# The state update of a delta-rule attention, one product per head instead of one per pair of heads

## What was changed

Step KU computed a pair of heads at once: 128 weight columns (two heads, 64 each) against 96 moving columns (two heads, 48 each). That gives four blocks, of which VectorE reads two, head 2i in rows 0 to 63 and head 2i+1 in rows 64 to 127; the two cross blocks were never read. Now each head has its own product, 64 weight columns against 48 moving columns, and the outputs go in turn to rows 0 to 63 and rows 64 to 127 of the same bank, at the places where VectorE reads. The cross blocks are not written. A unit has 24 such matmuls where it had 12.

```diff
                     for i in range(PAIRS):
                         for n, (w, x) in enumerate(((kc_hi, U_hi), (kc_hi, U_lo), (kc_lo, U_hi))):
-                            mm = nc.tensor.matmul(psC[:, 2 * D * i:2 * D * (i + 1)], w[:, t, 2 * i:2 * i + 2, :].rearrange("p h d -> p (h d)"),
-                                                  x[:, 2 * i:2 * i + 2, :].rearrange("p h d -> p (h d)"), start=(n == 0), stop=(n == 2))
+                            for j in range(2):
+                                h = 2 * i + j
+                                mm = nc.tensor.matmul(psC[j * DP:(j + 1) * DP, D * h:D * (h + 1)], w[:, t, h, :], x[:, h, :],
+                                                      start=(n == 0), stop=(n == 2), skip_group_check=True)
                 mm.then_inc(s_cmm, 1)
```

## The program it belongs to

```python
k_n = k / (np.linalg.norm(k, axis=-1, keepdims=True) + 1e-06)
for t in range(S):
    kt, vt, bt = (k_n[:, :, t], v[:, :, t], beta[:, :, t, None])
    y[:, :, t] = np.einsum('bhd,bhde->bhe', q[:, :, t], state)
    v_old = np.einsum('bhde,bhd->bhe', state, kt)
    state = state + bt[:, :, :, None] * np.einsum('bhd,bhe->bhde', kt, vt - v_old)
...
x = (silu(norm(y) @ w_gate) * (norm(y) @ w_val)) @ w_out
h = x @ w_in
return (h * np.tanh(np.log1p(np.exp(h)))) @ w_out2
```

## Where the time went without the edit

| what | value |
|---|---|
| time, median of 3 runs | 1137.21 us (1135.53 to 1137.49) |
| the profiled execution | 1135.02 us, span 1133.2 us |
| granted TensorE clock, mean | 0.992 of full speed |
| TensorE matmul busy | 1070.7 us, 94% of the span, 15964 matmuls |
| TensorE weight load busy | 830.1 us |
| VectorE, ScalarE, GpSimd busy | 553.4, 629.7, 457.7 us |
| KU (L1203), three groups of 96 matmuls of 128x96 | 14.1 us each, 206 ns for one |
| one matmul of U1 (L1178), 128x48 f16 | 185 ns |
| one f32 transpose of xn (L1210), 128x128 | 276 ns |

### Profiler output for the unedited kernel

The page is one execution under the profiler, slowest core; times in us unless marked ns, Lnnn a source line. Parts: engine busy times, 40 slices in busy tenths (PEclk is TensorE's granted clock), DMA queues, the critical chain, the costliest instruction groups (busy, mean ns, idle before and its releaser), DMA issues.

```text
span 1133.2 us, 36364 instructions
## 1 busy us (share of the span) xinstructions
PE 1070.7 (94%) x15964; PEld 830.1 (73%) x15964; DVE 553.4 (49%) x1021; ACT 629.7 (56%) x1217; POOL 457.7 (40%) x315
## 2 busy tenths in 40 slices
PE   1577999999999999999999999999999999999998
PEld 0346999999999999999999999974444444444443
DVE  5887666666666666666666653354122222212111
ACT  4576777777777777777766765464232333333322
POOL 2777666666666666666666662000000000000000
PEclk9979999999999999999999999999999999999999
DMA  3340111011011101111111000250000001010000
GB/s 118 118 112 24 30 29 33 25 39 33 26 31 38 30 25 37 31 31 31 31 31 31 17 17 10 101 174 28 28 29 28 29 1 56 1 56 1 29 1 28
DMA packets 40332, 44.47 MB, mean 39 GB/s; under 512 B 6000, under 2 KB 34288, under 8 KB 39792
## 3 DMA queue, kind: packets, MB, share of 16 engines
q1 hardware_dynamic: 40176, 42.15, 12.4%
HBM read 32.70 MB, written 9.44 MB: 37 GB/s over the span
## 4 chain that ended last, share of the span: by engine, by line
PE 90%; POOL 4%; DVE 2%; issue 2%; ACT 1%; DMA 0%; SPq 0%; ACTq 0%; DVEq 0%; POOLq 0%
PE bank L1232 25%; PE bank L1270 16%; PE bank L1285 16%; PE bank L1245 13%; PE bank L1140 3%; PE bank L1114 3%; PE bank L1156 3%; PE bank L1154 2%; POOL Noff L635 2%; PE bank L1196 1%; PE bank L1192 1%; PE bank L1173 1%; PE bank L1203 1%; PE bank L1094 1%; PE bank L1183 1%
## 5 line engine op out<-in xcount | busy, mean ns | idle before, releaser
L635 POOL TENSOR_TENSOR Noff<-NA_hi,const 128x512 f16<-128x512 f16 (+1 forms) x144 | 261.6, 1832 | 117.6 <-ACT NA_hi L689 117.6
L1048 DVE TENSOR_TENSOR g_lo<-gg,g_hi 128x512 f16<-128x512 f32 x96 | 66.4, 692 | 258.7 <-ACT gg L849 258.6
L846 ACT ACTIVATE g_hi<-bank 128x512 f16<-128x512 f32 x96 | 57.3, 597 | 235.3 <-PE bank L1270 235.3
L1232 PE MATMUL bank<-xT_hi,wv_hi 128*128 128x128 f16 x864 | 156.4, 219 | 2.0 <-DVE hid_lo L998 2.0
L1232 PE MATMUL bank<-xT_hi,wg_hi 128*128 128x128 f16 x864 | 157.7, 219 | 0.0
L1232 PE MATMUL bank<-xT_lo,wg_hi 128*128 128x128 f16 x864 | 157.6, 219 | 0.0
L1232 PE MATMUL bank<-xT_hi,wg_lo 128*128 128x128 f16 x864 | 157.5, 219 | 0.0
L1245 PE MATMUL bank<-hid_hi,wo_hi 128*128 128x128 f16 x864 | 156.3, 219 | 1.2 <-DVE hid_lo L998 1.2
L1232 PE MATMUL bank<-xT_lo,wv_hi 128*128 128x128 f16 x864 | 156.3, 219 | 0.0
L1232 PE MATMUL bank<-xT_hi,wv_lo 128*128 128x128 f16 x864 | 156.2, 219 | 0.0
L1245 PE MATMUL bank<-hid_lo,wo_hi 128*128 128x128 f16 x864 | 156.0, 219 | 0.0
(11 more groups left out here) (149 smaller groups left out, 2950.1 us busy)
## 6 DMA issues: line engine op xcount, KB each, us to landing
stage<-w_out SPq DMA_DIRECT2D x7, 768.0 KB, 4.9
k_raw<-k_tok SPq DMA_DIRECT2D x24, 192.0 KB, 2.4
q_raw<-q_col SPq DMA_DIRECT2D x48, 96.0 KB, 2.7
v_raw<-v_tok SPq DMA_DIRECT2D x24, 192.0 KB, 2.8
x_col<-x2T SPq DMA_DIRECT2D x24, 192.0 KB, 2.1
xt<-x_col SPq DMA_DIRECT2D x6, 768.0 KB, 4.8
out_col<-ot SPq DMA_DIRECT2D x6, 768.0 KB, 3.5
stage<-w_in SPq DMA_DIRECT2D x3, 1024.0 KB, 5.1
```

What stands on the lines that cost most here:

```text
L635: nc.gpsimd.tensor_tensor(Noff[:, u.par, level % 2, hs, :], NA_hi[:, u.tri, hs, 0, :], mask, ALU.mult).then_inc(s_pm, 1)
L846: nc.scalar.activation(g_hi[:, x.f % 4, :], HB[x.f % 4][:, :], ACT.Mish, scale=1.0 / W_SCALE).then_inc(s_ghi, 1)
L1048: nc.vector.tensor_tensor(g_lo[:, x.f % 4, :], gg[:, x.f % 2, :], g_hi[:, x.f % 4, :], ALU.subtract).then_inc(s_glo, 1)
L1232: mm = nc.tensor.matmul(out[:, m * P:(m + 1) * P], w[:, k, f * P:(f + 1) * P], x[:, u.par, k, :], start=(k == 0 and i == 0), stop=(k == KT ...
```

## Timing with the edit

About level: a run takes 0.16% more time than it did.

The changed kernel takes 1138.91 us (median, 1137.23 to 1139.89) where the kernel before takes 1137.05 us in the same runs (1135.47 to 1137.49). The ratio is 1.0016, with a 95% interval of 1.0010 to 1.0023: slower by 1.9 us, a small loss, but one that lies clear of the noise.

A forecast was written before the change was run, and what follows sets the result against it. TensorE was taken to bound the kernel; a unit's state update would take 0.86 us (pairs held by loads) or 0.80, about 0.35 us above 0.51, times 24 is +8 us: 1146 us, range 1137 to 1162.

The forecast's parts named there:

- 0.79 for slower: Whole kernel: chance given to it coming out slower than before, against 0.14 for the same and 0.07 for faster.
- TensorE sets the pace: Stretch from 400 to 680 us: TensorE busy 277.84 of 280 us, so a state update's change counts in each of 24 units.
- entering and leaving the narrow layout costs 0.20 us a unit: Around the state update's narrow products: 0.10 us for leaving the split array, as much counted for entering it.
- products for lower and upper rows run side by side as the Gram pairs do: State update: lower and upper column halves work side by side, so 12 pairs take 0.30 us or a little more.
- a pair is held by its weight loads for 55 ns: State update, likeliest case: pairs overlap but loads hold each for 55 ns, 12 x 0.055 + 0.20 = 0.86 us a unit.
- 24 products of 25 ns without overlap: State update, the other sum for the likeliest result: 24 x 0.025 + 0.20 = 0.80 us, called about 0.35 us above 0.51.
- The case with a chance of 0.25: State update: narrow loads also go one by one, 24 x 0.055 + 0.20 = 1.52 us, +24 us, 1161 us; chance 0.25.
- The case of a faster kernel: State update: pairs overlap at 25 ns with no switch paid, 0.30 us a unit, -5 us, 1132 us; faster given 0.07.

## Looking back

### Why the prediction missed

The main cause: the change saves 0.11 us in the products of each unit and pays 0.19 us for passing from weights of 128 columns to weights of 64 columns and back again. The saving comes from pairs: a product that writes the lower 64 rows of the bank and one that writes the upper 64 run side by side, and a pair takes 31 ns where one wide product, 128 weight columns against 96 moving ones, took 42. TensorE is busy for 99% of the stretch from 400 to 680 us, so the difference, 0.077 us a unit in 24 units, is the whole of the +1.9 us. With narrow products for only half of the heads, but two such visits in a unit, the kernel took 7.5 us more than before (ratio 1.0066, 1.0051 to 1.0081), and each of the four passages showed as a distance of 0.12 to 0.14 us in the timeline. With only the moving side narrowed, 24 products of 48 moving columns on 128 weight columns, there was no gap at either end.

The forecast was 1146 us, 1137 to 1162, with 0.79 for slower; the kernel took 1138.91 us, slower by 0.16% (0.10% to 0.23%), +1.9 us where about +8 was forecast. Point by point:

- That TensorE sets the pace, so that a unit's difference is multiplied by 24: right. The distance from one state update to the next grew from 28.18 to 28.27 us, and nothing else moved.
- That entering and leaving the narrow layout costs 0.20 us a unit, taken from the 0.10 us gap behind the 64-row Gram products: right. Entering added 0.093 us and leaving 0.093 us. The Trainium skill, TensorEngine Tiling (Array Packing), Key Properties, says that changing the tiling mode, not just the tile, drains TensorE; the traces agree in the cost, with 0.09 us at each passage and none between lower and upper products. They don't show the array empty: the first narrow product starts 0.15 us after a wide one whose result is recorded as ending 0.22 us after its start. What they show is that the first narrow load starts only together with its product, where a wide load starts 0.05 us ahead.
- That products for lower and upper rows run side by side as the Gram pairs do: right. With all lower products first and all upper ones behind them, the kernel took 1144.21 us, and one product alone took the 31 ns that a pair takes when they alternate. With 64 weight columns against 96 moving columns a pair took 42 ns, as one wide product does.
- That a pair is held by its weight loads for 55 ns, a price carried over from f32 loads of 128 columns by halving it: wrong, and the step that failed. A pair takes 31 ns. The difference, 12 x 0.024 us x 24 units = 6.9 us, is nearly all of the 7.1 us between forecast and result. The price came from the distance of 0.11 us between f32 transposes. That is a distance between whole products, with 128 f32 moving columns in each, so it doesn't show what their loads cost. The same trace had f16 loads of 128 columns, one for each of eight products of 48 moving columns (L1178), and they kept up with 25 ns a product:

```profile
408.68 0.30 PEld L1178 LDWEIGHTS bank<-Zr,Tt 128*128 128x128 f16 x8
```

- That 24 products of 25 ns without overlap, 24 x 0.025 + 0.20 = 0.80 us, give the same 0.35 us above before: the subtraction is wrong, 0.80 - 0.51 is 0.29 us, or +7.0 us and not +8. The run side by side makes this sum void as well. Two roads to nearly one number were taken as support for each other, though each contradicted the other on the overlap. The sum from the terms that held is 12 x 0.031 + 0.20 = 0.57 us against 0.51 us, +1.5 us; the first pair took some 0.02 us more than the others, which brings it to about the measured +1.9 us.
- The case with a chance of 0.25, loads one by one, 55 ns each, and +24 us: ruled out. Even products that all write the same rows start 31 ns apart.
- The case of a faster kernel, pairs at 25 ns and no passage paid, -5 us: it didn't come about, as the passages cost 0.19 us and a pair takes 31 ns.
- Chances: the kernel did come out slower, but by a small sum of two larger terms, and the 0.79 rested on the loads of 55 ns. With pairs side by side and the 0.20 us paid, the sum with the 25 ns of other 48-column matmuls was 12 x 0.025 + 0.20 = 0.50 us, no change at all. This case followed from the forecast's own rows and wasn't worked out; it should have carried much of the 0.79.

The Trainium skill, TensorEngine Tiling (Array Packing), Restrictions, says that column tiling disables Fast Weight Load. The records fit that in one way: a load of 64 columns lasts 113 ns in the changed kernel, one of 128 columns lasted 98 ns before. The Trainium skill, TensorE: Matmul & The Clock Gate, LDWEIGHTS (loading the stationary operand), gives the columns divided by 1.2 in ns for a load, 53 ns for 64 columns, an estimate by that page; the measured spacing of 31 ns, loads and products together, is shorter, and the measurement decides.

What holds a pair to 31 ns isn't settled. It isn't the 48 moving columns, since 48 more of them add only 11 ns and not 20 ns, an estimate from wide products of 96 and of 128 moving columns, which start 42 and 56 ns apart at the same granted clock of 1.00; and products of 48 moving columns with 128 weight columns start 25 ns apart. The load of the narrow weights would fit, but no run changed the loads alone. Nor is it shown why a load can't run ahead at a passage.

### What to carry to other kernels

Splitting weights into two halves of 64 columns ran two small products here in the time of one, but a short visit pays for both passages: here 0.19 us, and 0.02 us more for the first pair, against 0.011 us saved per pair of products. By these numbers, as an estimate, a visit of this size has to hold some 19 pairs to break even, and it held 12. Group narrow work into few long visits, and alternate the halves inside them: with all lower products first and all upper ones behind them, the kernel took 1144.21 us. When a price is needed for a form that the trace doesn't show, carry its extremes through the sum, and combine the terms that the rows do support before a central value is chosen.

### What the runs showed of the hardware that wasn't expected

- Products on 64 weight columns start 31 ns apart when all write the same 64 rows, and a lower and an upper one together also every 31 ns: the second is free.
- The pairing doesn't need alternation by one: with all lower products first, the last three of them and the first three upper ones still started side by side, which cut 24 places to 21. In all 24 units the first upper product started 25 or 26 ns ahead of the third-last lower one, which stands before it in the program. The record with the longer duration, 210 ns in place of 189, is taken for the upper one here, as it starts only 6 ns behind a lower product, and products in one half otherwise start 31 ns apart.
- The first narrow product or pair behind a passage took 0.05 us until the next, in place of 0.03, on top of the gap. With all lower products first, the first upper one, which has no passage ahead of it, took 0.05 us too, so this isn't a cost of the passage alone.
- At a passage the weight load, which in a row of wide products starts 0.04 to 0.05 us ahead of its product, starts only 1 to 5 ns ahead.
